# Local attention in bands of 32 queries and 38 keys, two bands to a transpose, the maximum subtracted on VectorE

### What does this kernel compute?

```python
batch, n_heads, seq, head_dim = 4, 8, 576, 64
factor = 4
q_d, k_d, v_d = means of q, k, v over groups of 4 positions
out_up = np.repeat(sm_attn(q_d, k_d, v_d), factor, axis=2)
mask = np.abs(pos[:, None] - pos[None, :]) < factor      # 3 keys to each side
scores = np.where(mask, scale * q @ k.T, -1e9)
scores = scores - scores.max(-1)
attn = np.exp(scores); attn = attn / (attn.sum(-1) + 1e-9)
return out_up + attn @ v
# then x = ((x@w1) * (x@w2)) @ w3 @ w_out, and one expert of 8 per token
```

### What was edited?

The windows stay nine to a pair, but each is cut into two bands of 32 queries with 38 keys, so that a row of probabilities has 38 elements a window and not 70. Two windows lie 64 columns apart in `pl`, and one transpose takes both (five transposes a pair, not nine). The score and value products are made band by band, twice as many with half the queries each. On VectorE the two halves become one instruction each, a subtraction of the maximum is added, and ScalarE takes one exponent over all windows. The output of the local half lies in two PSUM banks and is combined in two instructions. The transposes of the downsampled half's last tiles move into bank 7 and ahead. The values are loaded from an array in which the host has laid out the bands.

```diff
-    KW = QW + 2 * PAD
+    LW = QW // 2
+    KW = LW + 2 * PAD
+    NH = (NW + 1) // 2
+    KR = QW + KW
...
-    ptl = at("ptl", [KW, NW, P], F32, AT + 26752)
+    ptl = at("ptl", [KR, NH, P], F32, AT + 27776)
...
-    pl = [at(f"pl{b}", [P, NW, KW], F32, (TMP + 4608, FIX)[b]) for b in range(2)]
+    pl = [at(f"pl{b}", [P, NW, QW], F32, (TMP + 4608, FIX)[b]) for b in range(2)]
...
-        GROUPS = ((3, range(0, 4), ()), (4, range(4, 8), ()), (7, range(8, NW), range(0, ND)),
-                  (3, (), range(ND, 2 * ND)))
+        GROUPS = ((3, range(0, 4), ()), (4, range(4, NH), range(0, ND)), (7, (), range(ND, 2 * ND)))
...
+        PLACES = [NH * (n % 2) + n // 2 for n in range(NW)]
...
-                sp.dma_start(vw_b[b][:], bass.AP(v.tensor, i * (SP_ * D2),
-                                                 [[D2, KW], [QW * D2, NW], [1, D2]])).then_inc(s_vw[b], 16)
+                for odd, n in ((0, NH), (1, NW // 2)):
+                    sp.dma_start(vw_b[b][QW * odd:QW * odd + KW, 0:n], vwin[i, odd, :, 0:n]).then_inc(s_vw[b], 16)
...
             def scores_local(i, b, n):
-                for w in range(NW):
-                    o = ps[:, w // SL_A, (w % SL_A) * KW:(w % SL_A + 1) * KW]
-                    for h in (slice(0, DH), slice(DH, D2)):
-                        mm = nc.tensor.matmul(o[h], qk_b[b][h, 0, PAD + QW * w:PAD + QW * (w + 1)],
-                                              qk_b[b][h, 1, QW * w:QW * w + KW], start=True, stop=True)
+                for n_, w in enumerate(PLACES):
+                    for half in range(2):
+                        q0 = QW * w + LW * half
+                        for h in range(2):
+                            r = slice(DH * h, DH * (h + 1))
+                            o = slice(QW * h + LW * half, QW * h + LW * (half + 1))
+                            mm = nc.tensor.matmul(ps[o, 0, n_ * KW:(n_ + 1) * KW], qk_b[b][r, 0, PAD + q0:PAD + q0 + LW],
+                                                  qk_b[b][r, 1, q0:q0 + KW], start=True, stop=True)
...
             def transposes(i, b, groups):
-                    for w in windows:
-                        tr = nc.tensor.transpose(ps[0:KW, bank, P * n:P * (n + 1)], pl[b][:, w, :], ident[:])
+                    for n, w in enumerate(windows, len(tiles)):
+                        rows = KR if 2 * w + 1 < NW else KW
+                        tr = nc.tensor.transpose(ps[0:rows, bank, P * n:P * (n + 1)],
+                                                 pl[b][:].rearrange("p w k -> p (w k)")[:, P * w:P * w + rows], ident[:])
...
             def values_local(i, b, n):
-                for w in range(NW):
-                    for h in range(2):
-                        r = slice(DH * h, DH * (h + 1))
-                        mm = nc.tensor.matmul(ps[r, 5 + w // 8, QW * (w % 8):QW * (w % 8 + 1)], vw_b[b][:, w, r],
-                                              ptl[:, w, QW * h:QW * (h + 1)], start=True, stop=True)
+                for n_ in range(NW):
+                    odd, w = n_ % 2, n_ // 2
+                    k = slice(QW * odd, QW * odd + KW)
+                    for half in range(2):
+                        o = QW * w + LW * half
+                        for h in range(2):
+                            r = slice(DH * h, DH * (h + 1))
+                            c = QW * h + LW * half
+                            mm = nc.tensor.matmul(ps[r, 5 + odd, o:o + LW], vw_b[b][k, w, half, r],
+                                                  ptl[k, w, c:c + LW], start=True, stop=True)
...
             def exp_local(i, b):
-                for w in range(NW):
-                    if w in (0, SL_A):
-                        act.wait_ge(s_lmax, i * 2 + (1 if w == 0 else 2))
-                    ex = scaled(pl[b][:, w, :], pl[b][:, w, :], ACT.Exp, bias=nmax_l[:, w:w + 1])
+                act.wait_ge(s_lmax, i + 1)
+                scaled(pl[b][:, :, 0:KW], pl[b][:, :, 0:KW], ACT.Exp).then_inc(s_lexp, 1)
...
             def max_local(i, b):
-                for bank, (w0, w1_) in enumerate(HALVES):
-                    stt(pl[b][:, w0:w1_, :], ps[:, bank, 0:(w1_ - w0) * KW].rearrange("p (w k) -> p w k", k=KW),
-                        SCALE, band[:, w0:w1_, :], ALU.mult, ALU.add).then_inc(s_masked, 1)
-                for half, (w0, w1_) in enumerate(HALVES):
-                    dve.wait_ge(s_masked, i * 2 + half + 3)
-                    nc.vector.tensor_reduce(nmax_l[:, w0:w1_], pl[b][:, w0:w1_, :], AX_X, ALU.max, negate=True
-                                            ).then_inc(s_lmax, 1)
+                probs = pl[b][:, :, 0:KW]
+                stt(probs, ps[:, 0, 0:NW * KW].rearrange("p (w k) -> p w k", k=KW),
+                    SCALE, band[:], ALU.mult, ALU.add).then_inc(s_masked, 1)
+                nc.vector.tensor_reduce(nmax_l[:], probs, AX_X, ALU.max, negate=True).then_inc(s_lneg, 1)
+                tt(probs, probs, nmax_l[:].unsqueeze(2).to_broadcast([P, NW, KW]), ALU.add).then_inc(s_lmax, 1)
...
             def norm(i, done, probs, first, n, k, step):
-                    for half, (w0, w1_) in enumerate(HALVES):
-                        dve.wait_ge(s_lexp, i * 2 + half + 1)
-                        nc.vector.tensor_reduce(sum_all[:, w0:w1_], probs[:, w0:w1_, :], AX_X, ALU.add
-                                                ).then_inc(s_sum, 1)
+                    nc.vector.tensor_reduce(sum_all[:, cols], probs, AX_X, ALU.add).then_inc(s_sum, 1)
...
             def combine(i, hp, batch):
-                stt(x_t[:, hp, bass.ds(batch * S, S)].rearrange("p (q r) -> p q r", r=FACTOR),
-                    up[:].unsqueeze(2).to_broadcast([P, SD, FACTOR]), 1.0 / FACTOR,
-                    local.rearrange("p (q r) -> p q r", r=FACTOR), ALU.mult, ALU.add).then_inc(s_olfree, 1)
+                for odd, (q0, q1) in enumerate(((0, NH * QW // FACTOR), (NH * QW // FACTOR, SD))):
+                    local = ps[:, 5 + odd, 0:(q1 - q0) * FACTOR].rearrange("p (q r) -> p q r", r=FACTOR)
+                    done = stt(o[:, q0:q1], up[:, q0:q1].unsqueeze(2).to_broadcast([P, q1 - q0, FACTOR]), 1.0 / FACTOR,
+                               local, ALU.mult, ALU.add)
+                done.then_inc(s_olfree, 1)
```

More of the change, by code:

```diff
@@ L59, in leave, with attention_moe_kernel @@
         self.enter(0, 0)
-def attention_moe_kernel(nc, qk, v, w1, w2, w3t, wo, wg_rows, wgt, ew1, ew2, out):
+def attention_moe_kernel(nc, qk, v, vwin, w1, w2, w3t, wo, wg_rows, wgt, ew1, ew2, out):
     PAIRS, _, _, SP_ = qk.shape
@@ L115, in attention_moe_kernel @@
     qk_b = [at(f"qk_b{b}", [P, 2, SP_], F32, AT + 4672 * b) for b in range(2)]
-    vw_b = [at(f"vw_b{b}", [KW, NW, D2], F32, AT + 9344 + 4608 * b) for b in range(2)]
-    v4_b = [at(f"v4_b{b}", [HD, 2, FACTOR, D2], F32, AT + 18560 + 4096 * b) for b in range(2)]
-    ptl = at("ptl", [KW, NW, P], F32, AT + 26752)
-    ptd = at("ptd", [HD, 2 * ND, P], F32, AT + 31360)
+    vw_b = [at(f"vw_b{b}", [KR, NH, 2, D2], F32, AT + 9344 + 5120 * b) for b in range(2)]
+    v4_b = [at(f"v4_b{b}", [HD, 2, FACTOR, D2], F32, AT + 19584 + 4096 * b) for b in range(2)]
+    ptl = at("ptl", [KR, NH, P], F32, AT + 27776)
+    ptd = at("ptd", [HD, 2 * ND, P], F32, AT + 30336)
     x_t = at("x_t", [P, KD, N], F32, FO)
@@ L212, in attention_moe_kernel @@
         ps = ctx.enter_context(nc.psum_tensor("ps", [P, 8, 512], F32))
-        SL_A = (NW + 1) // 2
-        HALVES = ((0, SL_A), (SL_A, NW))
-        GROUPS = ((3, range(0, 4), ()), (4, range(4, 8), ()), (7, range(8, NW), range(0, ND)),
-                  (3, (), range(ND, 2 * ND)))
+        GROUPS = ((3, range(0, 4), ()), (4, range(4, NH), range(0, ND)), (7, (), range(ND, 2 * ND)))
         NG = len(GROUPS)
         FOLD_BANK = 5
-        O_D = NW * QW - 512
+        PLACES = [NH * (n % 2) + n // 2 for n in range(NW)]
+        O_D = (NW - NH) * QW
         s_const = sem("s_const")
@@ L242, in attention_moe_kernel @@
         s_masked, s_lmax, s_dmax, s_dmax0 = sem("s_masked"), sem("s_lmax"), sem("s_dmax"), sem("s_dmax0")
+        s_lneg = sem("s_lneg")
         s_lexp, s_dexp = sem("s_lexp"), sem("s_dexp")
@@ L445, in _ @@
             chain.link(nc.gpsimd.memset(band[:], 0.0))
-            for h in range(2):
-                t = band[h * QW:(h + 1) * QW]
+            for b in range(2):
+                chain.link(nc.gpsimd.memset(pl[b][:], 0.0))
+            for quarter in range(4):
+                t = band[quarter * LW:(quarter + 1) * LW]
                 select(t, ALU.is_ge, NEG, 0, [[0, NW], [1, KW]], -1)
                 select(t, ALU.is_ge, NEG, 2 * PAD, [[0, NW], [-1, KW]], 1)
-                select(t, ALU.is_ge, NEG, -PAD, [[QW, NW], [1, KW]], 0)
-                select(t, ALU.is_ge, NEG, S - 1 + PAD, [[-QW, NW], [-1, KW]], 0)
+                if quarter % 2 == 0:
+                    select(t[:, 0:1], ALU.is_ge, NEG, -PAD, [[0, 1], [1, KW]], 0)
+                else:
+                    last = PLACES.index(NW - 1)
```

(95 more changed lines are left out.)

### What did one profiled run look like?

How to read it: one execution, slowest core, us unless ns; L and a number is a source line. 1 busy time by engine, 2 the same in 40 slices (tenths; PEclk the granted TensorE clock), 3 DMA queues, 4 the chain that set the end, 5 groups by cost and what they waited for, 6 DMA issues and landing times.

```text
span 771.9 us, 14262 instructions
## 1 busy us (share of the span) xinstructions
PE 693.0 (90%) x4896; PEld 626.6 (81%) x4897; DVE 444.6 (58%) x964; ACT 299.1 (39%) x731; POOL 169.2 (22%) x178
## 2 busy tenths in 40 slices
PE   5898877788999999999999999419999999999993
PEld 4687666667999989989899898319899999899892
DVE  5348999995222746727647378814373665365350
ACT  5236676775221221212223112204363665455331
POOL 5205766744000010010000101320203203302101
PEclk9999899988999999999999999758999999999997
DMA  7825566633001002020010240023564665565300
GB/s 231 190 90 156 172 183 186 194 122 131 19 0 42 1 13 28 0 41 0 0 41 0 76 183 15 27 69 124 167 215 128 237 227 181 180 219 179 141 1 35
DMA packets 53615, 81.95 MB, mean 106 GB/s; under 512 B 10445, under 2 KB 28719, under 8 KB 53456
## 3 DMA queue, kind: packets, MB, share of 16 engines
q1 hardware_dynamic: 49088, 70.34, 29.5%
q0 software_dynamic: 4496, 11.19, 4.4%
HBM read 71.91 MB, written 11.18 MB: 108 GB/s over the span
## 4 chain that ended last, share of the span: by engine, by line
PE 75%; DVE 11%; issue 7%; DMA 4%; ACT 1%; POOL 1%; SPq 0%; DVEq 0%; ACTq 0%; POOLq 0%
PE ps L726 26%; PE ps L812 15%; PE ps L827 15%; PE ps L733 13%; PE ps L609 3%; DMA w_raw<-in_w3t 2%; DVE inv_all L1144 2%; PE ps L801 1%; DVE sum_all L1139 1%; DVE x_t L1169 1%; DVE max_d L1128 1%; DVE pl L1119 1%; DVE nmax_l L1123 1%; DVE wo_s L1090 1%; DVE inv_all L1146 1%
## 5 line engine op out<-in xcount | busy, mean ns | idle before, releaser
L726 PE MATMUL ps<-x_s,w_s 128*128 128x384 f32 x1152 | 200.9, 334 | 0.7 <-issue 0.7
L726 PEld LDWEIGHTS ps<-x_s,w_s 128*128 128x128 f32 x1152 | 199.9, 188 | 1.3 <-issue 0.9
L812 PE MATMUL ps<-x_s,w_s 128*128 128x320 f32 (+2 forms) x768 | 114.4, 311 | 5.1 <-issue 5.1
L812 PEld LDWEIGHTS ps<-x_s,w_s 128*128 128x128 f32 x768 | 113.5, 194 | 6.3 <-issue 5.9
L827 PE MATMUL ps<-w_s,h_s 128*128 128x512 f32 x504 | 116.3, 391 | 0.0
L827 PEld LDWEIGHTS ps<-w_s,h_s 128*128 128x128 f32 x504 | 94.1, 188 | 19.2
L733 PE MATMUL ps<-w3o_s,h_s 128*128 128x512 f32 x432 | 100.4, 391 | 0.0
L1207 DVE CUSTOM_DVE_ANT_0 junk<-x_sb,wg 128x512 f32<-128x512 f32 x136 | 93.7, 689 | 4.3 <-DVE logits L1207 1.3
L1200 DVE TENSOR_TENSOR p_sb<-a_sb,ps 128x384 f32<-128x384 f32 x48 | 26.6, 555 | 120.4 <-ACT a_sb L983 112.4
L733 PEld LDWEIGHTS ps<-w3o_s,h_s 128*128 128x128 f32 x432 | 80.6, 188 | 16.5
L1310 DVE SCALAR_TENSOR_TENSOR h_s<-ps,h_s 128x320 fp32r<-128x320 f32 (+2 forms) x64 | 30.9, 483 | 99.3 <-ACT h_s L1048 99.3
(11 more groups left out here) (128 smaller groups left out, 763.3 us busy)
## 6 DMA issues: line engine op xcount, KB each, us to landing
e_raw<-in_ew SPq DMA_DIRECT2D x16, 2048.0 KB, 8.6
qk_b<-in_qk SPq DMA_DIRECT2D x16, 582.0 KB, 3.8
vw_b<-in_v SPq DMA_DIRECT2D x16, 315.0 KB
v_b<-in_v SPq DMA_DIRECT2D x16, 288.0 KB
x_rows<-x_sb SPq DMA_DIRECT2D x18, 256.0 KB, 4.2
w_raw<-in_w3t SPq DMA_DIRECT2D x8, 512.0 KB, 6.0
w_raw<-in_w SPq DMA_DIRECT2D x16, 256.0 KB, 4.0
wo_raw<-in_wo SPq DMA_DIRECT2D x8, 256.0 KB, 5.2
```

The costliest lines, as they stand in the source:

```text
L726: mm = nc.tensor.matmul(ps[:, 2 * (f % 2) + w, 0:C], w_s[:, s, col:col + P], x_s[:, r, k, :], start=(k == 0 and n == 0), stop=(k == KD - 1 ...
L812: mm = nc.tensor.matmul(ps[:, f % 2, 0:width], w_s[:, s, k * FF + f * P:k * FF + (f + 1) * P], x_s[:, r, k, 0:width], start=(k == 0 and n ...
```

### How long did it take before?

| | before |
|---|---|
| median of 3 runs | 771.39 us (771.16 to 771.78) |
| span of the profiled execution | 771.9 us (no other time of that execution is recorded) |
| PE, DVE, ACT, POOL busy over the span | 90%, 58%, 39%, 22% |
| mean granted TensorE clock | 0.955 |

### What was expected?

VectorE was taken to bound the attention loop: 0.6 us saved a pair, about 8.5 us in fourteen, plus 1 to 2 us at the loop's end, gave 762 us, between 754 and 775 (faster 0.74, same 0.07, slower 0.19).

### Did it help?

Slower: a run takes 5.4% more time than it did.

The kernel became slower: 813.09 us (811.81 to 816.14, 4 runs) against 771.59 us in the same comparison, a ratio of 1.0543 with a 95% interval of 1.0517 to 1.0568. That is 41.5 us.

What follows compares the result with a forecast made beforehand.

Steps and rivals of the forecast that it cites:

- VectorE still sets the pace after the change: Attention loop: VectorE, busy 7.72 and 7.86 of 8.00 us a pair, sets the pace, so its savings per pair count.
- The forecast net gain of 0.6 us a pair on VectorE: VectorE in the attention loop: savings 1.05 + 0.55, costs 0.70, 0.17 and 0.13, net 0.6 us a pair.
- the forecast gain of some 9 us: Whole attention loop: about 8.5 us over fourteen pairs, plus 1 to 2 us at the loop's end.
- The mask, the maxima and the sums: VectorE, local rows cut from 630 to 342 elements: each of the three saves 0.35 us a pair, 1.05 together.
- combining the output in two instructions: VectorE, local half's output: the second combine instruction costs 0.13 us a pair.
- the scaling of a mean: VectorE's normalization: 1252 ns for 630 elements, scaled by size to 0.70 us for 342, saves 0.55 us a pair.
- The new subtraction of the maximum: VectorE, added instruction: costs 0.70 us a pair, priced like the small normalization.
- the 0.17 us for the wait on the maxima: VectorE, before the new subtraction: its wait on the maxima costs 0.17 us a pair.
- The feared other side: TensorE products keep 35 ns each, two stages grow 2.5 us a pair, pace 8.3 us, 776 us; chance of slower 0.19.
- the 25 of the estimate: TensorE's score and value products: with half the columns a record falls from 35 to 37 ns to some 25.

### Why was the prediction wrong?

**What made the kernel slower: the value loads run on two DMA engines.** The prediction weighed VectorE, ScalarE and TensorE, took VectorE for the pace and left the loads out. The change cuts the load of the values into bands of 38 rows, and such a load uses two of the sixteen DMA engines where the 70 rows before used 14. These two are full for some 9.7 us of every pair (an estimate from packet counts), the weight piece and the queries and keys that come behind land late (13.1 us after the issue instead of 4.0, and 8.3 instead of 3.8), and ScalarE stands idle 97.3 us before the weight casts (2.4 before). The pair goes from 8.0 to 10.8 us. With the same bytes loaded as 32 and 6 rows the kernel took 772.05 us and not 813; with 48 rows, ten of them unused, 772.66; and the kernel before took 826.35 us once its own load was cut so that 62 of 70 rows went over two engines. The loop's start, 8.2 us later, goes with it: the last pieces of the weights that are folded ahead of the loop queue behind the first value bands, and the one long wait for them grew from 5.8 to 13.8 us; with 48 rows it was 6.6 us and the loop started at 51.3 us, as before (51.4).

**The step that failed: that VectorE still sets the pace after the change, so that the change is worth what it saves there.** "In the attention loop VectorE sets the pace" was right for the kernel before, read from 7.72 and 7.86 us busy in 8.00. After the change VectorE was busy 6.8 to 6.9 us in 10, and the loads set the pace. That an engine paces the loop now says nothing about what paces it once another resource is made slower; the transfers were in the diff and in the DMA table of the page, and their price was put at nothing without a reason.

**The forecast net gain of 0.6 us a pair on VectorE was mis-sized as well.** With the load on 48 rows, which used sixteen engines, the pair took 7.91 us against 8.01, and the times were equal within 0.3%. So even with the loads kept fast the forecast gain of some 9 us would not have come. The mask, the maxima and the sums did save what was said, each from two instructions of about 0.5 and 0.43 us to one of 0.5, and combining the output in two instructions cost 0.15 more (forecast 0.13). What failed is the scaling of a mean: the normalization's 1252 ns for 630 elements were read as work and cut to 0.70 us for 342. They were 817 ns of work and a wait for GpSimd, and the wait doesn't shrink with the size: with GpSimd working it took 1234 ns after the change too, so 0.55 us of saving became nothing. The new subtraction of the maximum, priced at 0.70 us, took 1202 ns, of which 516 are its own. With the lengths measured without GpSimd in its place, the prediction's sum comes to 1.05 + 0.30 - 0.52 - 0.17 - 0.15 = 0.5 us a pair (an estimate; no row gives the 0.17 us for the wait on the maxima), close to the 0.6 forecast: there the errors in two terms cancelled. Summed over the instructions concerned (two on the local half, the normalization of the means, two small ones), VectorE waits 2.7 us a pair for GpSimd with the change on 48 rows and 2.0 before, worked out as their means with GpSimd working less those with it quiet. The change adds one more instruction that can wait, and 0.7 us of the saving goes there. With GpSimd's work taken out of both, the changed kernel took 752.33 us and the kernel before 759.39, 7.1 us apart, though the spread of single runs is as large and part of it is ScalarE's. The Trainium skill, "SBUF — State Buffer", section "SBUF: two separate sides", says that VectorE and GpSimd share a pair of ports under an exclusive lock, for VectorE instructions with two SBUF inputs or in a two-port mode. The runs agree: the subtraction is 516 ns without GpSimd and 1202 with, while the mask and the combine, which read one input from PSUM, and the reductions keep their 0.5 us either way.

**The feared other side, products that keep their 35 ns whatever their size, did not come.** At the full clock (1.00), with the load on 48 rows, the 72 records of the local scores ran in 0.84 us and those of the values in 1.35 us, 12 and 19 ns each and not the 25 of the estimate, where 36 records took 1.26 and 1.27 us before. Of one pair with 48 rows, and under it of one before:

```profile
128.55 0.85 PE L640 MATMUL ps<-qk_b 64*32 64x38 f32 x72
...
130.78 1.35 PE L685 MATMUL ps<-ptl,vw_b 38*64 38x32 f32 x72 [1.38 <-DVE x_t L1177]
```

```profile
98.25 1.26 PE L628 MATMUL ps<-qk_b 64*64 64x70 f32 x36
...
99.89 1.27 PE L671 MATMUL ps<-ptl,vw_b 70*64 70x64 f32 x36
```

TensorE's clock in the slower kernel (0.50 in many stretches, a mean of 0.899 over the span) fell to the lower level after a stretch in which it was busy for 4.88 of 10 us; with 48 rows the mean was 0.952 in the profiled execution, as before (0.955). The lower clock is not what made the kernel slow: in the chain of waits from 100 to 135 us the weight piece's load has 76.8% and TensorE's matmuls a tenth.

### What carries over to other kernels?

Count the DMA engines of every load that a change reshapes: here a load of 38 rows went over two engines and one of 48 over sixteen, and with two of them a load that had been hidden became the pace of the loop. It showed in the idle time before the users of other loads in the same queue. Before you scale a mean by its size, look at its spread in the timeline: the normalization before took 0.82 us in one pair and 1.52 in the next, the long one was partly a wait for GpSimd, and only the short one was work. Where an engine waits for another like this, an added short instruction can cost more than its own length: the subtraction's 0.52 us became 1.20.

### What did the runs show of the hardware that was not expected?

- The two engines moved packets of 5120 bytes in 196 ns and of 4096 in 159 ns, 26 bytes a nanosecond each, while the DMA share stood at 0.30 to 0.50 in stretches of 10 us: a mean over sixteen engines hides two that are full.
- A VectorE instruction on three elements a partition took 860 ns on average beside GpSimd and 168 ns without, as long a wait as that of instructions a hundred times its size.
- With 32 queries and 38 keys in place of 64 and 70 the local scores in float32 went from 1.26 us for 36 records to 0.84 us for 72, at the full clock.
